# Gate logits taken with the weights held still, on two column halves, and folded one chunk later

### What does this kernel compute?

```python
for t in range(S):
    state = alpha[:, :, t, :, None] * state + np.einsum('bhd,bhe->bhde', k[:, :, t], v[:, :, t])
    y[:, :, t] = np.einsum('bhd,bhde->bhe', q[:, :, t], state)
...
x = np.ascontiguousarray(attn_out.transpose(0, 2, 1, 3)).reshape(B * S, H * D)   # 3072 x 384
logits = x @ w_gate                                                              # 3072 x 8
flat = logits.flatten()
order = np.argsort(-flat)       # greedy: each token to its best expert with room, 384 places each
...
for e in range(E):
    mask = assigned == e
    h = np.maximum(x[mask] @ w1[e], 0.0)
    out[mask] = h @ w2[e]
...
h = x @ w_in
r = np.maximum(h, 0.0)
return (r * r) @ w_out
```

### What was edited?

Before, `x_col` is the stationary operand and the gate weights, padded to 96 columns, are the moving one; the result lies by token. After, the gate weights, padded to 64 columns, are stationary and `x_col` moves with 128 columns; head pairs 0 and 2 are added up on PSUM partitions 0 to 63, pairs 1 and 3 on partitions 64 to 127. The result lies by expert. ScalarE copies it to SBUF (`by_expert`), and a product with a constant (`fold`, 128x8, a one at rows e and 64 + e of column e) turns it and adds the halves, one chunk later. The first product now stands behind the product with the state. GpSimd makes the constant at the start.

```diff
-            wg = sb("wg", [R, NP, WIDE], fp32, early)
+            wg = sb("wg", [R, NP, H1], fp32, early)
+            by_expert = sb("by_expert", [P, C], fp32, early)
+            fold = sb("fold", [P, E], fp32, early)
...
+        part_ps = count_ps
...
+            gp.memset(fold[:], 0.0).then_inc(s_cst, 1)
...
+            pool.wait_ge(s_cst, CST0 + 5)
+            for hh in range(HH):
+                gp.affine_select(out=fold[:], in_=fold[:], pattern=[[-1, E]], compare_op=ALU.not_equal, fill=1.0,
+                                 base=-H1 * hh, channel_multiplier=1).then_inc(s_cst, 1)
+                pool.wait_ge(s_cst, CST0 + 6 + hh)
...
             def columns(i):
 
                 need(act, s_y, i + 1)
-                need(act, s_logit, i)
+                need(act, s_part_logit, i)
                 need(act, s_xt, i)
                 sc.copy(x_col[:], yt_ps[0:R, 0:W]).then_inc(s_xc, 1)
+
+            def experts(i):
+
+                need(act, s_part_logit, i)
+                need(act, s_logit, i - 1)
+                sc.copy(by_expert[:], part_ps[:, 0:C]).then_inc(s_by_expert, 1)
...
                     if c > 0 or not first:
                         rows(b, c - 1)
+                        experts(i)
                     if c < KV:
                         next_state(b, c)
...
             columns(NT - 1)
             rows(B - 1, NC - 1)
+            experts(NT)
...
+            def part_logits(i):
+                need(pe, s_by_expert, i - 1)
+                for p in range(NP):
+                    rows = slice(H1 * (p % 2), H1 * (p % 2) + H1)
+                    last = T.matmul(part_ps[rows, 0:C], wg[:, p, :], x_col[:, p * C:(p + 1) * C],
+                                    start=(p < 2), stop=(p >= 2))
+                last.then_inc(s_part_logit, 1)
+
             def logits(i):
-                need(pe, s_xc, i)
-                for p in range(NP):
-                    last = T.matmul(logit_ps[:, bass.ds((i - 1) * E, WIDE)], x_col[:, p * C:(p + 1) * C], wg[:, p, :],
-                                    start=(p == 0), stop=(p == NP - 1))
-                last.then_inc(s_logit, 1)
+                need(pe, s_by_expert, i)
+                T.matmul(logit_ps[:, bass.ds((i - 1) * E, E)], by_expert[:], fold[:], start=True, stop=True).then_inc(s_logit, 1)
...
                     if c > 0 or not first:
                         x_rows(i)
-                    if first and c == 1:
-                        pe.wait_ge(s_wg, HH * 16)
-                    if c > 0 or not first:
-                        logits(i)
+                    if c > 1 or not first:
+                        logits(i - 1)
                     if c > 0:
...
+                    if first and c == 1:
+                        pe.wait_ge(s_wg, HH * 16)
+                    if c > 0 or not first:
+                        part_logits(i)
                     if c < KV:
...
             x_rows(NT)
+            part_logits(NT)
+            logits(NT - 1)
             logits(NT)
```

More of the change, by code:

```diff
@@ L44, in gla_greedy_moe_ffn_kernel @@
     CST0 = 3
-    WIDE = HH * D
     PIECE = 1024
@@ L240, in gla_greedy_moe_ffn_kernel @@
         s_logit = sem("s_logit")
+        s_part_logit = sem("s_part_logit")
+        s_by_expert = sem("s_by_expert")
         s_store = [sem(f"s_store{i}") for i in range(2)]
@@ L418, in _ @@
             gp.memset(causal[:], 1.0).then_inc(s_cst, 1)
-            pool.wait_ge(s_cst, CST0 + 4)
+            pool.wait_ge(s_cst, CST0 + 5)
[3 more added lines that the diff above has]
+                pool.wait_ge(s_cst, CST0 + 6 + hh)
             gp.affine_select(out=ident[:], in_=ident[:], pattern=[[-1, P]], compare_op=ALU.not_equal, fill=1.0,
@@ L557, in _ @@
             rows(B - 1, NC - 1)
-            act.wait_ge(s_cst, CST0 + 7)
+            experts(NT)
+            act.wait_ge(s_cst, CST0 + 10)
             sc.mul(minus[:], ident[:], -1.0).then_inc(s_whi, 1)
@@ L681, in _ @@
             scan_start(0, 1)
-            dve.wait_ge(s_cst, CST0 + 7)
+            dve.wait_ge(s_cst, CST0 + 10)
             for b in range(B):
@@ L689, in _ @@
             dve.wait_ge(s_logit, NT)
-            dve.wait_ge(s_cst, CST0 + 23)
+            dve.wait_ge(s_cst, CST0 + 26)
             flat = key_hi[:].rearrange("p t e -> p (t e)")
@@ L982, in attention @@
                     last.then_inc(s_y, 1)
-            pe.wait_ge(s_cst, CST0 + 7)
+            pe.wait_ge(s_cst, CST0 + 10)
             for b in range(B):
```

### What did one profiled run look like?

One profiled execution on the slowest core, in us unless ns is written; L12 is line 12 of the kernel. 1 busy time (PEld: TensorE's weight loads), 2 busy tenths in 40 slices (PEclk: granted clock), 3 DMA queues, 4 the chain that ended last, 5 costly groups with the idle time before them and its releaser, 6 DMA issues.

```text
span 879.3 us, 19065 instructions
## 1 busy us (share of the span) xinstructions
PE 831.8 (95%) x7000; PEld 778.6 (89%) x7000; DVE 531.5 (60%) x1108; ACT 317.0 (36%) x630; POOL 265.3 (30%) x266
## 2 busy tenths in 40 slices
PE   3999998847999999999999999999999999999995
PEld 3888886527999999999999999999999999999995
DVE  7688894666576658565756585668556752542210
ACT  2344445542225322522262226133513442252332
POOL 8345440020025203511251134024402530341233
PEclk9799999986999999999999999999999999999998
DMA  6677664230023101300130023002300320230000
GB/s 185 173 196 195 197 181 137 115 138 33 2 73 87 39 0 72 98 27 0 72 98 27 0 72 107 18 0 84 113 0 1 112 84 1 72 100 28 1 1 27
DMA packets 28298, 65.14 MB, mean 74 GB/s; under 512 B 5216, under 2 KB 11360, under 8 KB 28256
## 3 DMA queue, kind: packets, MB, share of 16 engines
q1 hardware_dynamic: 25184, 55.12, 20.3%
q0 software_dynamic: 3072, 9.44, 3.3%
HBM read 55.10 MB, written 9.44 MB: 73 GB/s over the span
## 4 chain that ended last, share of the span: by engine, by line
PE 84%; DVE 8%; issue 4%; POOL 2%; DMA 1%; SPq 1%; ACT 1%; DVEq 0%; POOLq 0%; ACTq 0%
PE bank L1033 15%; PE bank L1035 14%; PE bank L1034 14%; PE bank L1110 7%; PE bank L1111 6%; PE bank L1112 6%; PE bank L995 4%; PE bank L941 3%; PE bank L979 3%; PE bank L928 2%; PE bank L961 2%; PE bank L1132 2%; PE bank L972 1%; PE bank L947 1%; PE bank L922 1%
## 5 line engine op out<-in xcount | busy, mean ns | idle before, releaser
L475 POOL TENSOR_TENSOR h_lo<-sq_h,h_hi 128x384 fp32r<-128x384 f32 x128 | 141.8, 1107 | 439.9 <-ACT h_hi L596 439.9
L868 DVE SCALAR_TENSOR_TENSOR sq_h<-bank,relu_h 128x384 f32<-128x384 f32 x128 | 71.2, 557 | 132.8 <-ACT relu_h L591 127.8
L1033 PE MATMUL bank<-x_hi,wi_hi 128*128 128x384 f32 x384 | 132.1, 344 | 0.4 <-DVE x_lo L862 0.4
L1110 PE MATMUL bank<-wo_hi,h_hi 128*128 128x384 f32 x384 | 131.6, 343 | 0.7
L1035 PE MATMUL bank<-x_hi,wi_lo 128*128 128x384 f32 x384 | 129.6, 337 | 0.0
L1111 PE MATMUL bank<-wo_lo,h_hi 128*128 128x384 f32 x384 | 129.6, 337 | 0.0
L1112 PE MATMUL bank<-wo_hi,h_lo 128*128 128x384 f32 x384 | 129.3, 337 | 0.0
L1034 PE MATMUL bank<-x_lo,wi_hi 128*128 128x384 f32 x384 | 128.7, 335 | 0.0
L596 ACT CAST h_hi<-sq_h 128x384 fp32r<-128x384 f32 x128 | 65.7, 514 | 148.1 <-DVE sq_h L868 148.1
L591 ACT ACTIVATE relu_h<-bank 128x384 f32<-128x384 f32 x128 | 62.8, 491 | 93.9 <-PE bank L1035 92.5
L583 ACT ACTIVATE h_hi<-bank 128x384 fp32r<-128x384 f32 x64 | 31.5, 492 | 159.2 <-PE bank L1035 159.2
(11 more groups left out here) (167 smaller groups left out, 1560.4 us busy)
## 6 DMA issues: line engine op xcount, KB each, us to landing
raw<-in_w SPq DMA_DIRECT2D x48, 512.0 KB, 4.0
a_sb<-in_alpha SPq DMA_DIRECT2D x48, 96.8 KB, 2.4
k_sb<-in_k SPq DMA_DIRECT2D x48, 96.0 KB, 2.4
q_sb<-in_q SPq DMA_DIRECT2D x48, 96.0 KB, 2.5
v_sb<-in_v SPq DMA_DIRECT2D x24, 192.0 KB, 3.0
x_rows<-x_row SPq DMA_DIRECT2D x24, 192.0 KB, 2.7
staged<-in_w_out SPq DMA_DIRECT2D x6, 512.0 KB, 8.6
raw<-in_w_in SPq DMA_DIRECT2D x3, 512.0 KB, 7.4
```

Source lines behind the costliest of these rows:

```text
L475: gp.tensor_tensor(h_lo[:, (FB1 + m) % NB, :], sq_h[:, m % 2, :], h_hi[:, (FB1 + m) % NB, :].bitcast(fp32), ALU.subtract).then_inc(s_sqlo, 1)
L868: V.scalar_tensor_tensor(sq_h[:, m % 2, :], h_ps[(DB + FB1 + m) % NB][:, 0:CAP], 0.0, relu_h[:, m % 2, :], ALU.max, ALU.mult).then_inc(s_f ...
L1033: T.matmul(ps, w_hi, m_hi_, start=start, stop=False)
L1110: T.matmul(ps, h_hi[:, o, toks], wo_hi[:, cols], start=(m == 0), stop=False)
```

### How long did it take before?

| | |
|---|---|
| median of 3 runs | 880.52 us (879.87 to 880.81) |
| the profiled execution's own time | 881.3 us |
| its span in the profile | 879.3 us |
| TensorE matmul busy, whole span | 831.8 us (95%) |
| TensorE matmul busy, 40 to 120 us | 79.70 us of 80 |
| VectorE busy, 40 to 120 us | 67.52 us |
| ScalarE busy, 40 to 120 us | 34.16 us |
| GpSimd busy, 40 to 120 us | 39.77 us |
| granted TensorE clock, 20 to 40 us, then to 140 us | 0.70, then 1.00 of full |

### What happened to the run time?

Faster: a run takes 0.75% less time than it did.

The kernel with the change takes 872.4 us (median of 9 runs, 870.98 to 875.89), beside it on the same chip the kernel before takes 880.24 us (9 runs, 876.07 to 882.92). The ratio is 0.9925, with an interval from 0.9906 to 0.9944: 6.6 us faster, 4.9 to 8.3. The ratio and its interval are worked out from all the runs and not from the two medians, which lie 7.8 us apart; a run more than 1.5% above the fastest of its kernel is slow and left out of the ratio, here one run of one experiment (938.96 us). 4.9 us were forecast.

The account below looks back on a forecast made before the run. The prediction took TensorE to set the pace in the attention stage. From 880.5 us it took off 5.5 us over 24 chunks and added 0.6 us for end and start: 875.6 us, between 872.5 and 879.0.

Parts of the forecast that it names:

- TensorE sets the pace of the attention stage: Attention stage: a chunk's products follow each other back to back on TensorE; the old logits hold it 0.97 us a chunk.
- 5.37 us, 24 times: Attention stage on TensorE before the change: the period of one chunk and how often it occurs.
- The product on halves costs 0.06 us a record, like the output product: New logits product on TensorE: priced after output product L979, about 0.06 us a record, 0.5 us for 8.
- The fold costs the 0.12 us a record of a full weight load: Fold on TensorE: 2 records priced like the old logits records, as if weight loading were their limit, 0.24 us.
- ScalarE's copy is hidden: Each chunk: the 128x128 copy, estimated 0.25 to 0.3 us, falls into ScalarE's 2.36 us wait before the state.
- 0.4 us given back at the end of the stage: Attention stage's end: the fold waits for row copy and second copy, then runs before VectorE reads logits; about 0.4 us.
- The net of a chunk, 0.23 us: TensorE, each chunk: 0.97 - 0.50 - 0.24 = 0.23 us saved, 5.5 us over 24.
- The start: 0.2 us allowed: Kernel start: GpSimd's extra work should vanish behind the loads; 0.2 us allowed.
- 5.5 less 0.6: Whole kernel: 5.5 us saved over 24 chunks, 0.6 us added back, from 880.5 to 875.6 us.

### Why was the prediction right, and where its sum was off?

The change makes the kernel faster by 6.6 us (interval 4.9 to 8.3); 4.9 us were forecast. The main cause is TensorE's time in each chunk: the logits held it for 0.97 us and now hold it for 0.71 us, 0.48 for the product on column halves and 0.23 for the fold. From the scores of the 4th chunk to those of the 24th, this and its consequences make 102.22 - 97.04 = 5.18 us in the traces.

**TensorE sets the pace of the attention stage: right.** The 0.26 us taken from it came off the chunk, which went from 5.37 to 5.07 us, and with the fold made twice the chunk took 5.29 us, 0.22 us of it again. (The prediction's "5.37 us, 24 times" holds for the middle chunks of a batch; the last takes 4.67 us and the first 4.36, and they too became 0.30 us shorter.)

**The product on halves costs 0.06 us a record, like the output product: right.** 0.48 us was measured for 8 records, 0.5 forecast. With all head pairs on one half the same records took 0.92 us and the kernel 883.1 us, slower than before the change (879.1 us). So it is the overlap of the two halves that pays. The Trainium skill, TensorE: Matmul & The Clock Gate, section on packing small matmuls, says that matmuls on different tiles of the array run concurrently; the traces agree, with 0.06 us a record on alternating halves and 0.115 us on one.

**The fold costs the 0.12 us a record of a full weight load: right.** 0.23 us for two records, though they move only 8 columns.

**ScalarE's copy is hidden: right, and only because of the chunk's delay.** It took 0.27 us, in ScalarE's idle time. With the fold in the same chunk TensorE waited for it, the two products held it for 1.34 us instead of 0.71, and the kernel took 886.4 us.

**0.4 us given back at the end of the stage: the sign right, the size half of it.** From the start of the last row copy to VectorE's reading of the logits it was 0.88 us before and is 1.70 us after, 0.82 us more. The prediction had the second copy follow the row copy at once. It waited 0.48 us more, for the fold of the chunk before, which stands behind the last product on halves and still read the buffer (`by_expert`) that the copy fills. Whether that fold placed ahead of the last product would win this back was not tried.

**The net of a chunk, 0.23 us: a little small at first, then given back.** In the steady chunk it was 0.30 us: 0.26 from the logits and 0.04 from the update of the state, which now holds TensorE for 0.46 us instead of 0.50. TensorE's weight loads, before and after:

```profile
71.15 0.48 PEld L972 LDWEIGHTS bank<-v_sb,k_rows 128*64 128x64 f32 x15 [0.18 <-issue]
```

```profile
64.03 0.30 PEld L952 LDWEIGHTS bank<-fold,by_expert 128*128 128x128 f32 x2
...
64.36 0.82 PEld L981 LDWEIGHTS bank<-q_sb,state 48*48 48x48 f32 x16
...
65.36 0.42 PEld L946 LDWEIGHTS bank<-x_col,wg 112*64 112x64 f32 x8 [0.18 <-issue]
...
65.75 0.54 PEld L996 LDWEIGHTS bank<-v_sb,k_rows 128*64 128x64 f32 x15
```

Before, they paused 0.18 us for the change of layout between the state product and the update of the state; now they pause as long before the product on halves, and the update behind it, in the same layout, follows without a pause. The Trainium skill, TensorEngine Tiling (Array Packing), section Key Properties, says that changing the tiling mode drains TensorE; the 0.18 us without a wait in the traces agrees with that, but from the fold, on the whole array, to the state product, on quarters of it, the loads paused only 0.03 us.

But 20 times 0.30 is 6 us and only 5.18 came. The rest was lost in the second chunk of the batches, to a wait that the kernel before didn't have. The trace after, all engines, there:

```profile
78.53 1.18 POOL L442 TENSOR_TENSOR k_sb<-k_sb,rest 112x512 f32<-112x512 f32 x1
...
79.12 1.67 DVE L656 TENSOR_TENSOR_SCAN fwd<-a_sb,inv_at 112x516 f32<-112x516 f32 x1
...
80.72 0.33 DVE L671 COPY state_t<-bank 112x192 f32<-112x192 f32 x1
...
80.76 1.16 PE L963 MATMUL bank<-q_sb,k_sb 48*128 48x128 f32 x16
80.87 1.18 POOL L438 TENSOR_TENSOR q_sb<-q_sb,fwd 112x512 f32<-112x512 f32 x1 [1.17 <-DVE fwd L656]
...
80.97 2.17 DVE L647 TENSOR_TENSOR_SCAN rest<-a_sb,one_at_gap 112x516 f32<-112x516 f32 x1
81.08 1.01 ACT L548 ACTIVATE state<-state_t,rest 112x48 f32<-112x48 f32 x4 [1.25 <-DVE state_t L671]
...
81.99 0.56 ACT L527 COPY x_col<-bank 112x512 f32<-112x512 f32 x1
...
82.70 0.57 PE L939 MATMUL bank<-ident,x_col 112*128 112x112 f32 x4 [0.24 <-ACT x_col L527]
```

VectorE's scan at 79.12 us took 1.67 us, behind a product of GpSimd, where the same scan took 1.28 us before the change and with the fold made twice. So VectorE copies the state only at 80.72 us, with the next chunk's scores already due; ScalarE scales the state behind it, copies `x_col` behind that, and TensorE, which wants `x_col`, pauses. The second chunks of three batches took 5.11, 5.50 and 5.46 us, where the middle ones took 5.06 or 5.07. VectorE has little slack any more: 77.80 us busy of 80. With the fold made twice its busy time was 70.44 us and those chunks took 5.28 and 5.29 us, no longer than the others, which is why the second fold cost 3.4 us in all and not 5.

**The start: 0.2 us allowed, and a missing term.** The prediction allowed 0.2 us for GpSimd's extra work at the start, and nothing for the clock. TensorE's first scores came 0.50 us later (11.24 us, 10.74 before). With the constant made at a later place in the changed kernel they came at 10.61 us, and it took 872.6 us all the same, so that these 0.5 us are not shown to cost anything. The clock weighs more. In the profiled executions TensorE ran at 1.2 GHz for some 13.6 us between 18 and 33 us before the change and for some 6.8 us with it, and the fourth chunk began 3.26 us earlier, of which the shorter chunks explain less than 1 us. That is most of the difference between 4.9 us and the 8.7 us between these two executions.

How much of it belongs to the change is open. A second trace of the changed kernel has no half clock there, so the length varies by itself. The kernel before ran between 875.1 and 883.8 us in 57 runs, the changed one between 870.2 and 876.0 in 20. The shortest runs are 4.95 us apart, close to the sum as forecast; the ratio says 6.6, and the other 1.7 us goes with how often a kernel comes near its shortest time: 12 of 57 runs before and 13 of 20 after lie within 2.5 us of it, and 26 of 35 of the four altered forms of the changed kernel (leaving out one of 939 us) within 2.5 us of theirs. The traces point the same way: behind the first chunk's products the two with the old product have half clock for some 13.5 us, those with the product on weights held still for 6.8, 0, 0, some 3.5 and some 10 us, and in the one execution that took 939 us for 123 us. They are few. What in the change makes the difference was not found. Moving the constant's making to a later place left the changed kernel at 872.6 us, and adding it alone to the kernel before gave a ratio of 0.9982 (0.9959 to 1.0005), with 6 of 12 runs near the shortest, so the later start of TensorE is neither shown to be the reason nor ruled out as a part of it.

**The sum is in part luck.** Leaving out the clock, the traces give 5.18 us for 20 chunks, an estimated 1.1 us for the other chunks (0.49 in the one that has no fold yet, 0.30 in two more), less 0.82 us at the end and 0.50 us at the start: some 5.0 us. The forecast, 5.5 less 0.6, came near that because both the gain and the costs were priced too low.

### What carries over to other kernels?

A small product that uses half of the array's columns or fewer gained nothing by being narrow: with 128 moving columns on one half it cost 0.115 us a record, with 96 on the whole array 0.12. Hold the narrow operand still, put alternate terms of the sum on the two column halves, here 0.06 us a record, and let a tiny product add them up. It paid here because TensorE sets the pace, and only with the copy between the two hidden behind a chunk's delay; without that the kernel took 886.4 us, more than before the change. After such a gain look at the engine that was second: here VectorE went from 84% to 97% of the stretch from 40 to 120 us, in part by waiting for GpSimd, and 0.9 of 6.1 us in 20 chunks were already lost behind it. A further microsecond won on TensorE may well be lost the same way; no run tried it.

### What did the runs show of the hardware?

- A scan of VectorE and an elementwise product of GpSimd, both with two operands in SBUF, hardly ran side by side: the one that began second took longer by most of what was left of the first. In the trace after, the scan at 80.97 us behind a GpSimd product that began at 80.87 and took 1.18 us took 2.17 us; the line below has the mean of such scans between the 4th and the last chunk, 1.88 us. Alone the same scan took 1.22 us (at 161.42 us in the trace with the fold in its own chunk). The other way round, with the scan at 76.37 us first (1.21 us), the GpSimd product at 76.53 us took 2.03 instead of 1.18 us. The GPSIMD Engine Reference of the Trainium skill, in its table of specifications, names this contention for VectorE instructions with two SBUF inputs; the traces agree.

```profile
L647 DVE TENSOR_TENSOR_SCAN rest<-a_sb,one_at_gap 112x516 f32<-112x516 f32 x19 | 35.8, 1882 | 0.0
```

- So VectorE's busy time can rise by waiting: it did the same work in each chunk before and after, and the shorter chunk explains a rise from 84% to 89%, not to 97%. The mean of the same scan was 1.48 us before, between 40 and 120 us, since it now begins just behind GpSimd's product more often.
- The granted clock in the records can miss a stretch: in the kernel before with the constant added it shows 1.00 from 20 to 30 us while 16 records took 2.08 us instead of 1.16. In the trace with the fold made twice it shows 1.00 at 18.22 us, where 16 records took 1.95 us instead of 1.08. The duration of a known group is the surer sign.
- The fold on 64 rows was slower than on 128, 0.17 us more with the pause before it, although it reads less. The transposes before it use the whole array, so the layout changes there, as it doesn't for the fold on 128 rows; that this is the cause isn't shown.
